# Two visits of small matmuls joined: step 0's scores with the next chunk's Gram products, and step 0's read-out with step 1's values

## What was changed

In chunks 2 to 5, P0 goes from half step 4 to half step 6, directly in front of the Gram products S1 (chunk 5 has none); its lent bank moves with it, and VectorE takes it there. In chunks 1 to 5, Y0 goes from half step 21 to 22, directly in front of V1. ScalarE takes Y0 one half step later (22), and VectorE takes V1 in 23 and not in 22.

```diff
--- before.py
+++ after.py
@@ -55,12 +55,12 @@
          "V1", "YT0")
 ORDER_1 = ("Q0", "KS0", "P0", "T1", "S1", "T0", "M1", "F1", "V0", "SN0", "S0", "KS1", "Y0", "V1", "Q1", "SN1", "P1",
            "YT0", "Y1", "YT1", "KS0")
-ORDER = ("Q0", "P0", "T1", "S1", "T0", "M1", "F1", "S0", "V0", "SN0", "KS1", "Y0", "V1", "Q1", "SN1", "P1", "YT0", "Y1", "YT1",
+ORDER = ("Q0", "T1", "P0", "S1", "T0", "M1", "F1", "S0", "V0", "SN0", "KS1", "Y0", "V1", "Q1", "SN1", "P1", "YT0", "Y1", "YT1",
          "KS0")
 
 
 LENT_1 = {"KS0": 4}
-LENT = {"P0": 4, "M1": 12, "V0": 16, "SN0": 18, "KS1": 20, "V1": 22, "SN1": 24, "Y1": 26}
+LENT = {"P0": 6, "M1": 12, "V0": 16, "SN0": 18, "KS1": 20, "V1": 22, "SN1": 24, "Y1": 26}
 LENT_AHEAD = {"KS0": 28}
 CONTENT = {}
 
@@ -859,8 +859,8 @@
             high_weights(7)
             yield
             yield
+            yield
             take_y(1, "Y0")
-            yield
             yield
             take_transposes(1, "Q1", qT)
             yield
@@ -1791,11 +1791,11 @@
             yield
             yield
             yield
-            scores(c, 0)
             yield
             if after:
                 keys_transposed(c + 1, 1)
             yield
+            scores(c, 0)
             if after:
                 gram(c + 1, 1)
             yield
```

More of the change, by code:

```diff
@@ L1298, in attention @@
             yield
-            take_p(c, "P0")
             yield
             yield
+            take_p(c, "P0")
             if after:
```

## What the kernel has to compute

```python
k_n = k / (np.linalg.norm(k, axis=-1, keepdims=True) + 1e-06)
for t in range(S):                                   # S = 768, D = 48, B*H = 32
    kt, vt, bt = (k_n[:, :, t], v[:, :, t], beta[:, :, t, None])
    y[:, :, t] = np.einsum('bhd,bhde->bhe', q[:, :, t], state)
    v_old = np.einsum('bhde,bhd->bhe', state, kt)
    state = state + bt[:, :, :, None] * np.einsum('bhd,bhe->bhde', kt, vt - v_old)
x = y.transpose(0, 2, 1, 3).reshape(3072, 384)
h = x @ w_in                                         # 384 -> 2048
x = (np.maximum(h, 0) + np.log1p(np.exp(-np.abs(h)))) @ w_out
h = x @ w2_in
return (h * np.cos(h)) @ w2_out
```

## Baseline

| | us |
|---|---|
| time, median of 3 (991.14 to 994.9) | 991.19 |
| the profiled execution's own time | 991.74 |
| its span in the trace | 989.5 |
| PE busy | 953.4 (96%) |
| DVE busy | 732.7 (74%) |
| ACT busy | 517.6 (52%) |
| POOL busy | 328.1 (33%) |

### Profiler output for the unedited kernel

One profiled execution on the slowest core, in us unless ns is written; L12 is line 12 of the kernel. 1 busy time (PEld: TensorE's weight loads), 2 busy tenths in 40 slices (PEclk: granted clock), 3 DMA queues, 4 the chain that ended last, 5 costly groups with the idle time before them and its releaser, 6 DMA issues.

```text
span 989.5 us, 23560 instructions
## 1 busy us (share of the span) xinstructions
PE 953.4 (96%) x10018; PEld 794.6 (80%) x10018; DVE 732.7 (74%) x1133; ACT 517.6 (52%) x854; POOL 328.1 (33%) x417
## 2 busy tenths in 40 slices
PE   3689999999999999999999999999999999999998
PEld 3678788888888888788788888888888888888897
DVE  5979886877788687856645768868878777688775
ACT  5755745464564456344546545555455455554543
POOL 2089559705920880295002892100101001000000
PEclk9889999999999999999999999999999999999999
DMA  9323132103200310101007211001102001010011
GB/s 217 62 50 82 33 74 56 36 18 58 58 1 19 66 49 2 35 18 48 18 4 246 73 32 64 1 1 26 40 1 65 0 14 51 1 30 4 1 33 32
DMA packets 110679, 42.50 MB, mean 43 GB/s; under 512 B 89040, under 2 KB 105936, under 8 KB 110576
## 3 DMA queue, kind: packets, MB, share of 16 engines
q1 hardware_dynamic: 105984, 39.73, 16.1%
q10 hardware_dynamic: 4592, 1.28, 0.7%
HBM read 31.56 MB, written 9.44 MB: 41 GB/s over the span
## 4 chain that ended last, share of the span: by engine, by line
PE 81%; DVE 11%; POOL 5%; issue 2%; ACT 1%; DMA 0%; SPq 0%; DVEq 0%; POOLq 0%
PE quad L1900 15%; PE bank L1878 8%; PE bank L1879 8%; PE bank L1880 8%; PE quad L1907 8%; PE bank L1900 7%; PE quad L1878 4%; PE quad L1880 4%; PE quad L1879 4%; PE bank L1907 3%; POOL inv L576 3%; DVE blk L1047 2%; POOL blk L573 2%; PE quad L1898 1%; PE bank L1433 1%
## 5 line engine op out<-in xcount | busy, mean ns | idle before, releaser
L1386 DVE TENSOR_TENSOR g_lo<-tmp,g_hi 128x512 fp32r<-128x512 f32 x186 | 147.6, 794 | 6.4
L1878 PE MATMUL bank<-x_hi,wi_hi 128*128 128x512 f32 x372 | 146.5, 394 | 0.0
L1880 PE MATMUL bank<-x_hi,wi_lo 128*128 128x512 f32 x372 | 145.0, 390 | 0.0
L1879 PE MATMUL bank<-x_lo,wi_hi 128*128 128x512 f32 x372 | 145.0, 390 | 0.0
L1900 PE MATMUL quad<-g_hi,wo_hi 128*128 128x512 f32 x368 | 143.6, 390 | 0.0
L1900 PE MATMUL quad<-g_hi,wo_lo 128*128 128x512 f32 x368 | 143.4, 390 | 0.0
L576 POOL TENSOR_TENSOR inv<-inv,blk 128x31 f32<-128x31 f32 (+15 forms) x155 | 119.3, 770 | 12.1
L1907 PE MATMUL quad<-g_lo,wo_hi 128*128 128x512 f32 x368 | 117.3, 389 | 0.0
L613 POOL TENSOR_TENSOR x_lo<-x_raw,x_hi 128x1536 fp32r<-128x1536 f32 x6 | 23.2, 3862 | 269.2 <-ACT x_hi L645 269.2
L939 ACT ACTIVATE tmp<-bank,consts 128x512 f32<-128x512 f32 x72 | 49.7, 690 | 119.0 <-PE bank L1880 119.0
L1384 DVE CAST g_hi<-tmp 128x512 fp32r<-128x512 f32 x186 | 95.8, 515 | 19.7 <-PE quad L1907 0.5
(11 more groups left out here) (229 smaller groups left out, 1947.5 us busy)
## 6 DMA issues: line engine op xcount, KB each, us to landing
stage<-in_moe_w_in SPq DMA_DIRECT2D x32, 192.0 KB, 2.9
stage<-in_moe_w_out SPq DMA_DIRECT2D x8, 768.0 KB, 6.2
qn<-in_q SPq DMA_DIRECT2D x24, 192.0 KB
x_t<-x_res SPq DMA_DIRECT2D x6, 768.0 KB, 3.4
x_raw<-x_t SPq DMA_DIRECT2D x6, 768.0 KB, 5.0
res_v<-in_v SPq DMA_DIRECT2D x22, 192.0 KB, 3.7
out_x<-res SPq DMA_DIRECT2D x160, 24.0 KB, 1.5
kn<-in_k SPq DMA_DIRECT2D x32, 96.0 KB, 3.2
```

The source lines that it names most:

```text
L1386: nc.vector.tensor_tensor(lo, g, hi.bitcast(FP32), ALU.subtract).then_inc(g_ready, 1)
L1878: mm(dst, wi_hi[:, ft, kt, :], hi[:, kt, :], start=(kt == 0), stop=False)
L1879: mm(dst, wi_hi[:, ft, kt, :], lo[:, kt, :], start=False, stop=False)
L1880: last = mm(dst, wi_lo[:, ft, kt, :], hi[:, kt, :], start=False, stop=(kt == KT - 1))
```

## Measured

The kernel now needs 0.56% more time.

The kernel takes 997.90 us (median of 8 runs, 995.61 to 1000.57) against 991.71 us for the kernel before (8 runs, 990.86 to 994.90): 6.2 us more, ratio 1.0056 with a 95% interval of 1.0043 to 1.0068 (the ratio on record; the quotient of the two medians is 1.0062). The range of 989.9 to 993.2 us did not hold. The profiled execution is the fastest of the eight, 995.61 us with a span of 993.7 us. So the traces, of which the one before has 989.5 us, show 4.2 us of the difference; each kernel has one trace only, and a trace has no interval.

What follows compares the result with a forecast made beforehand. TensorE was taken to bound the kernel. From 991.2 us, 1.5 us of waits for keys less 1.0 us saved by five joins gave 991.7; the prediction was 991.6 us, range 989.9 to 993.2.

Steps and rivals of the forecast that it cites:

- The engine that sets the time: Whole kernel: TensorE sets the time, busy in 953.4 of 989.5 us, and the change removes no matmul.
- The scores: T1 in chunks 2 to 4: without P0 ahead it waits about 0.5 us each for the scaled keys, 1.5 us.
- The saving of a join: Joined visits to small tiles: 0.2 us saved each, counted for three at P0 and two at V1, 1.0 us.
- The read-out: Y0 joined to V1: in chunks 2 to 4 the saving turns into wait for g_hi, made late by VectorE.
- The rival: Chunks with P0's and S1's masks together: activation and lent bank both late, some 2 us in each of three; slower 0.04.

## Review

### Why the prediction was wrong

The main cause: Y0 (the read-out of step 0) was a cushion. Its 2.3 us of small matmuls stood between KS1 (the keys on the state) and the `product1` that needs KS1's lent bank back, and covered VectorE's late take of it. With the whole change the kernel took 997.90 us and not 991.71. With Y0 moved out, `product1` waited for that take in four chunks, 3.4 us in the trace. The second part is the same kind of thing: VectorE's take of V1 (the values) was moved behind an activation, and another `product1` waited 1.7 us for it in chunk 1. With the move of the read-out alone the kernel took 998.59 us, with the move of the scores alone 992.80. With the take of KS1 put ahead of one transpose the changed kernel took 994.35 us instead of 997.90; with the take of V1 put back it took 994.86; with both, 993.67, against 991.7 to 992.1 for the kernel before. So the two late takes hold about 4.2 of the 6.2 us in the medians.

The traces allow a narrower reading. From the start of the first `product2` to the start of the 81st lie chunks 1 to 5, where all the moved work stands; what follows took 455.3 us in every trace.

| kernel | first, us | 81st, us | between, us |
|---|---|---|---|
| before | 79.08 | 534.15 | 455.07 |
| before, take of KS1 ahead of one transpose | 79.71 | 533.66 | 453.95 |
| scores moved alone | 79.16 | 535.38 | 456.22 |
| read-out moved alone | 82.42 | 540.66 | 458.24 |
| the whole change | 78.76 | 538.41 | 459.66 |
| the whole change, take of KS1 ahead | 78.67 | 535.81 | 457.14 |
| the whole change, take of V1 put back | 78.62 | 536.78 | 458.16 |
| the whole change, both | 82.20 | 538.72 | 456.52 |

There the change costs 4.6 us, of which the two edits to the takes give back 2.5 and 1.5 alone and 3.1 together; the 1.5 us that then remain are close to the 1.2 us of the scores alone. The 4.6 us are, by the waits, 5.2 for the two takes, 0.7 for the keys and 1.0 more of gaps without a releaser, less 1.2 for g_hi and 1.1 that the joins saved. The gaps are a part whose cause is open. The other 1.6 us between the medians lie in executions that have no trace.

- **The engine that sets the time.** That TensorE bounds the kernel, and that the change removes no work from it, was right.
- **The scores.** It was said that joining P0 (the scores) to S1 (the Gram products) makes T1 (the keys turned) wait 0.5 us for the scaled keys in chunks 2 to 4, as T1 is due earlier without P0 in front of it: 1.5 us, against 0.6 us saved. With the scores alone moved, the trace shows 0.68, 0.54 and 0.54 us, the stretch of the table grows by 1.2 us where 0.9 follows from the prediction, and the kernel takes 992.80 us, ratio 1.0000. Right. In the whole change the keys cost only 0.7 us, with both takes mended 1.5; so TensorE's other waits seem to give VectorE the time for them.
- **The saving of a join.** It was put at 0.2 us, the changeover times on both sides of a visit. The whole change shows about 0.10 us, short by half. Between the `product2` behind 121 us and a matmul of V0 in chunk 5, both of which exist in both traces, the time grew from 361.76 us (482.94 - 121.18) to 366.72 (487.58 - 120.86), by 4.96, while the waits in between grew by 5.69: from 2.23 (0.41 + 0.44 + 0.42 + 0.58 + 0.38) to 7.92 (0.54 + 1.74 + 0.34 + 0.96 + 0.20 + 0.96 + 1.03 + 0.19 + 0.96 + 1.00). That leaves 0.73 us for seven joins. It is no constant: chunk 5, where no wait changes and one join stands, took 89.08 us (449.33 to 538.41) and not 89.45 (444.70 to 534.15), 0.37 us less.
- **The read-out.** It was said that the wait for g_hi, on VectorE's chain, would swallow its saving in chunks 2 to 4 and nothing more. This step failed: the wait for g_hi fell to 0.3 us, and waits of 5.1 us for two lent banks, a term put at nothing, took its place. The prediction followed g_hi, which is the next product's input, and left out the other thing that a product waits for: the bank it writes to. Where a job between a lender and its next user is moved away, the take of the lent bank has that much less time. A late bank was thought of for the scores alone, and not for KS1 and V1.
- **The rival.** The slower case that was named (masks of P0 and S1 together and a lent bank late, 997.5 us) came near the measured time by coincidence, as it happened in another place: the lent bank was late on the read-out's side, and with P0, S1 and their masks together and Y0 in its old place the kernel took 992.80 us. The chance of 0.04 for slower was too low.

The Trainium skill's page TensorEngine Tiling (Array Packing), section PSUM Bottleneck, warns that tiling speeds up TensorE but not the emptying of PSUM, which can then be what bounds. The trace agrees in part: KS1's 64 small matmuls take 1.1 us of TensorE, and its bank is free only 4.2 us after they begin. But the operation that empties it takes 0.55 us; it is late because VectorE does two transposes of 2.0 us first.

### What to carry to other kernels

Before moving a job out of a half step, list for the product behind it both what it reads and what it overwrites, and compare the due time without the job with the end of the last reader of each bank: here 3.3 us against 4.2 us after KS1 (the keys on the state) began. The trace of the kernel before shows both: `product1` at 320.40, 2.33 us of it due to Y0, and the end of the first take at 318.97, with KS1 begun at 314.75. When a job and the take of its result are moved together, look at what the take now stands behind; a take behind a 3.4 us activation (from 143.04 to 146.40) made `product1` wait 1.74 us. Where both engines are that tightly coupled, a saving of 0.1 us per changeover is smaller than the waits it opened (0.2 to 1.74 us).

Read a change of a few us from one stretch of the traces, between two events that all kernels have, and not from the medians alone: here the executions of one kernel lie up to 5.3 us apart, as much as the change costs, and a part of that stands outside the stretch (78.6 to 82.4 us ahead of it).

### What the runs showed of the hardware

- **Gaps in the middle of a group of matmuls.** V1 stood still for 1.03 and 1.00 us in chunks 3 and 4 of the changed kernel, between matmuls of one group, where the profile shows nothing waited for; the kernel before has such gaps too (0.58 and 0.41 us), at other groups. With both takes mended they were 0.4 to 0.9 us. The supply of instructions is a candidate: all 14 such gaps between 100 and 540 us in the eight traces end 2.2 to 2.7 us after a packet of the instruction queue began (325.19 us for the gap that ends at 327.40), and those packets come some 8.5 us apart. That is a coincidence in time and no proof; no experiment was made on it. The Trainium skill's page Runtime: NRT & Kernel Launch, section Instruction fetch mechanics, says that the sequencer brings its instructions in blocks of 16 KiB and that crossing a block is mostly hidden. The profile's instruction queue agrees on the block (79 packets, 1.29 MB); whether these gaps are crossings that were not hidden no run shows.
- **The cast of g_hi.** With no GpSimd instruction beside it the 128x512 cast took 0.43 us each of 136 times in the kernel before. It took 1.92 us at 143.84 us in the kernel after, while GpSimd ran a product of two SBUF tensors of 128x1024 for 2.38 us from 143.09 on. In each of the eight traces four casts stand beside that product; they took 0.99 to 1.93 us, and every one ended 0.28 or 0.29 us after the product did, whenever it had begun. The operation ahead of the cast, which reads PSUM, took its usual 0.69 us beside the same product. The Trainium skill's GPSIMD Engine Reference, section Specifications, says that GpSimd shares its SBUF interfaces with VectorE, with contention for VectorE instructions in a two-port mode or with two SBUF inputs. The trace agrees in that the long casts stand beside that product; which mode the cast runs in it does not show, and no run took GpSimd's work away.
- **Spread.** The eight executions of the changed kernel lie within 5.0 us, 25 of the kernel before within 5.3 us. The traces show a part of it: the first `product2`, ahead of all that was moved, starts at 78.6 to 79.7 us in six of them and at 82.2 and 82.4 us in two (of executions of 996.34 and 998.18 us). In those two TensorE's granted clock was 0.85 on the mean of the first 100 us, against 0.88 to 0.93 in the others, so that more of that time was at the lower of its two levels (1.2 and 2.4 GHz). It is not all of the spread: the slowest execution of the changed kernel, 1000.57 us, had a mean clock of 0.989 and the fastest 0.987.
